# First transform of batch 0 ahead of the mixing stage, that of batch 1 within it

## The diff under test

Each round of `dft1` now holds one batch only, its two partition halves being two halves of the round. Eight rounds of batch 0 come first; `dft1` of batch 1's rounds stands in steps 1 to 8 of mixing, ahead of `mix(i)`, and its copies at the end of those steps on ScalarE and VectorE. Two PSUM banks go to these rounds, so the sums of `mix` have one bank each, where there were two taken in turn. SyncE issues the later loads of x, and the tables, behind waits for earlier ones; loads of `w1` start after `dft2(0)` and come in another order. The mixing weights are split in parts. Cut to its core:

```diff
 K1 = (N1 + 1) // 2
 DC = DIM // P
 IDLE_PASSES = 7
-ROUNDS, RCH = 16, P // 16
-X_RANGES = ((0, 1), (1, 2), (2, 4), (4, 6), (6, 9), (9, 12), (12, 14), (14, 15), (15, 16))
+ROUNDS, RCH, HALVES = 8, 8, 2
+X_RANGES = ((0, 1), (1, 2), (2, 4), (4, 6), (6, 7), (7, 8)), ((0, 2), (2, 4), (4, 6), (6, 8))
 F_SPLIT, F_PARTS = 19, ((0, 4), (4, 10), (10, 19), (19, 24))
 TOKENS = BATCH * SEQ
 HALF = K1
 WCH = 512
 NWCH = WCOLS // WCH
 HALF_CH = WCH // 2
+W_ORDER = [*range(3, 11), *range(3), *range(11, NWCH)]
+W_MIXING = 2 * 11
 PCOLS = WCOLS // PAIRS

 CLASSIC = 2
...
-
-        def pa_bank(i):
-            return 7 if i % 2 else 2
-
-
-        def pb_bank(i):
-            return 6 if i % 2 else 3
+        def u_of(n, half):
+            b, t = divmod(n, ROUNDS)
+            at = (t * HALVES + half) * RCH
+            return u[:, b, :, :, at:at + RCH].rearrange("p k r n -> p (k r) n")
+
+
+        def round_bank(n, half):
+            return (2 * (n % 4) if n < ROUNDS else 6) + half
+
+
+        def u_bank(n, half):
+            return bank[:, round_bank(n, half), 0:RCH * 2 * K1].rearrange("p (n q) -> p q n", q=2 * K1)
+
+
+        PA_BANK, PB_BANK = 2, 3


         def x_slot(pair):
...
         @block.sync
         def _(sp):

-            def load_x(i):
-                at = slice(*X_RANGES[i])
-                sp.dma_start(xt[:, at, :, :, :], x[:, at, :, :, :]).then_inc(x_in[i], 16)
+            def load_x(b, i):
+                at = slice(*X_RANGES[b][i])
+                sp.dma_start(xt[b][:, at, :, :], x[b, at, :, :, :].rearrange("t c p n -> p t c n")).then_inc(x_in[b][i], 16)

             def load_f(i):
                 first, last = F_PARTS[i]
                 else:
                     sp.dma_start(f2[:, :, :, :], f[:, 1 + F_SPLIT:, :, :]).then_inc(f_in[i], 16)

-            for i in range(4):
-                load_x(i)
+            for i in range(3):
+                load_x(0, i)
             sp.dma_start(wraw[:, 0:2, :, :], w_mix).then_inc(w_in, 16)
-            for i in range(4, 7):
-                load_x(i)
+            load_x(0, 3)
             load_f(0)
-            for i in range(7, len(X_RANGES)):
-                load_x(i)
+            for i in range(4, 6):
+                sp.wait_ge(x_in[0][i - 2], 16)
+                load_x(0, i)
+            sp.wait_ge(x_in[0][4], 16)
             sp.dma_start(consts[:, :], cst).then_inc(consts_in, 16)
-            for i in range(1, len(F_PARTS)):
-                load_f(i)
+            sp.wait_ge(x_in[0][5], 16)
+            load_f(1)
+            load_x(1, 0)
+            sp.wait_ge(f_in[1], 16)
+            load_x(1, 1)
+            sp.wait_ge(x_in[1][0], 16)
+            load_f(2)
+            sp.wait_ge(x_in[1][1], 16)
+            load_x(1, 2)
+            sp.wait_ge(f_in[2], 16)
+            load_x(1, 3)
+            load_f(3)

             def load_w1(j):
                 sp.dma_start(w1f[:, j * WCH:(j + 1) * WCH], w_ff[j, :, :]).then_inc(w1_in[j], 16)
...

             for b in range(BATCH):
                 sp.dma_start(y_spill[b, :, :].rearrange("(s m) n -> s m n", s=K1)[:, P:GROUP * BLOCKS, :],
                              f[0:K1, 0:4, :, :].rearrange("s (q a) c m -> s q (a c m)", q=2)).then_inc(pad_in, 16)
-            for j in range(4):
+            sp.wait_ge(dft2_done, DC)
+            for j in W_ORDER[0:4]:
                 load_w1(j)
             for i in range(2):
                 sp.dma_start(c2s[i][:, :], c2[i, :, :]).then_inc(c2_in, 16)
                 if i >= 3:
                     read_v(i - 3)
                 if i + 4 < NWCH:
-                    load_w1(i + 4)
+                    load_w1(W_ORDER[i + 4])
             def spill(pair):
                 sp.wait_ge(plus_done, 2 * pair + 2)
...
                 pe.matmul(bank[:, 7, 0:P], idle[:, 0:P], idle[:, P:2 * P], start=True, stop=True)
             pe.wait_ge(c1_in, 16)

-            def dft1(t):
-                for n in range(RCH):
-                    for b in range(BATCH):
-                        rows = slice(b * N2, b * N2 + N1)
+            def dft1(n):
+                b, t = divmod(n, ROUNDS)
+                for i, (first, last) in enumerate(X_RANGES[b]):
+                    if t == first:
+                        pe.wait_ge(x_in[b][i], 16)
+                if n >= 4:
+                    done = n - 3 if n < ROUNDS else n
+                    pe.wait_ge(u_act, done)
+                    pe.wait_ge(u_dve, done)
+                for m in range(RCH):
+                    for half in range(HALVES):
+                        rows = slice(half * N2, half * N2 + N1)
                         for c in range(DC):
-                            mm = pe.matmul(bank[c * N2:(c + 1) * N2, 2 * (t % 4) + b, n * 2 * K1:(n + 1) * 2 * K1],
-                                           xt[rows, t, c, n, :], c1s[rows, :], start=True, stop=True)
-                            if n == RCH - 1:
-                                mm.then_inc(dft1_done[b], 1)
-
-            for t in range(ROUNDS):
-                for i, (first, last) in enumerate(X_RANGES):
-                    if t == first:
-                        pe.wait_ge(x_in[i], 16)
-                if t >= 4:
-                    pe.wait_ge(u_act, t - 3)
-                    pe.wait_ge(u_dve, t - 3)
-                dft1(t)
+                            mm = pe.matmul(bank[c * N2:(c + 1) * N2, round_bank(n, half), m * 2 * K1:(m + 1) * 2 * K1],
+                                           xt[b][rows, t, c, m * N2:(m + 1) * N2], c1s[rows, :], start=True, stop=True)
+                            if m == RCH - 1:
+                                mm.then_inc(dft1_done[half], 1)
+
+            for n in range(ROUNDS):
+                dft1(n)

             def dft2(i):
                 b, k = mixing(i)
...
             def mix(i):
                 par = i % 2
                 pe.wait_ge(sxh_ready, i + 1)
-                if i >= 2:
-                    pe.wait_ge(pa_taken, i - 1)
-                o = bank[:, pa_bank(i), 0:DIM]
+                if i >= 1:
+                    pe.wait_ge(pa_taken, i)
+                else:
+                    pe.wait_ge(wm_hi, 1)
+                    pe.wait_ge(wm_lo, 1)
+                o = bank[:, PA_BANK, 0:DIM]
                 for c in range(DC):
                     pe.matmul(o, sxh[par][:, c, :], wh[:, 0, c, :], start=(c == 0), stop=False)
                     pe.matmul(o, sxh[par][:, c, :], wl[:, 0, c, :], start=False, stop=False)
                 mm.then_inc(pa_done, 1)
                 pe.wait_ge(xrh_ready, i + 1)
                 pe.wait_ge(xrl_ready, i + 1)
-                if i >= 2:
-                    pe.wait_ge(z_ready, i - 1)
+                if i >= 1:
+                    pe.wait_ge(z_ready, i)
+                else:
+                    pe.wait_ge(wm_hi, 2)
+                    pe.wait_ge(wm_lo, 2)
+                    pe.wait_ge(wm_sum_lo, 1)
                 for part, w, q in ((0, 2, 1), (1, 1, 0)):
-                    o = bank[:, pb_bank(i), part * DIM:(part + 1) * DIM]
+                    o = bank[:, PB_BANK, part * DIM:(part + 1) * DIM]
                     for c in range(DC):
                         pe.matmul(o, xrh[par][:, c, q, :], wh[:, w, c, :], start=(c == 0), stop=False)
                         pe.matmul(o, xrh[par][:, c, q, :], wl[:, w, c, :], start=False, stop=False)
...
                     pe.wait_ge(xl_ready, t + 1)
                 if t == 0:
-                    pe.wait_ge(w_hi, 4 * p + 2)
-                    pe.wait_ge(w_lo, 4 * p + 2)
+                    pe.wait_ge(w_hi, max(4 * p + 2, W_MIXING))
+                    pe.wait_ge(w_lo, max(4 * p + 2, W_MIXING))
                 if G <= 1:
...
             pe.wait_ge(u_act, ROUNDS)
             pe.wait_ge(u_dve, ROUNDS)
             dft2(0)
-            pe.wait_ge(wm_hi, 1)
-            pe.wait_ge(wm_lo, 1)
             for i in range(MIX):
+                if i + 1 == KP:
+                    pe.wait_ge(u_act, 2 * ROUNDS)
+                    pe.wait_ge(u_dve, 2 * ROUNDS)
                 if i + 1 < MIX:
                     dft2(i + 1)
                 if i >= 2:
                     idft2(i - 2)
+                if 1 <= i <= ROUNDS:
+                    dft1(ROUNDS + i - 1)
                 mix(i)
             idft2(LAST - 1)
             pe.wait_ge(c2_in, 16 * 2)
             pe.wait_ge(v_in[0], 16 * KP)
             unit_idft1(0)
             unit_idft1(1)
-            pe.wait_ge(z_ready, LAST)
-            for i in range(2, 5):
+            pe.wait_ge(pa_taken, MIX)
+            unit_idft1(2)
+            pe.wait_ge(z_ready, MIX)
+            for i in range(3, 5):
                 unit_idft1(i)
             idft2(LAST)
             for i in range(5, GROUPS):
...
             act.wait_ge(const_set, 1)
             act.activation(sine_table[:, :], half_pi[:, :], ACT.Sin)

-            def copy_u(t):
-                act.wait_ge(dft1_done[0], DC * (t + 1))
-                act.activation(u_of(0, t), u_bank(0, t), ACT.Copy).then_inc(u_act, 1)
```

(81 more changed lines are left out.)

## What the kernel has to compute

```python
def _attn_ref(x, w_r, w_i, b_r, b_i):            # x: 2 x 3008 x 256, w_r and w_i: 256 x 256
    X = np.fft.rfft(x, axis=1)
    Yr = Xr @ w_r - Xi @ w_i + b_r
    Yi = Xr @ w_i + Xi @ w_r + b_i
    Yr = np.sign(Yr) * np.maximum(np.abs(Yr) - 0.01, 0.0)   # Yi the same
    return np.fft.irfft(Yr + 1j * Yi, n=3008, axis=1)

def reference(...):                              # 6016 tokens of 256, hidden width 2048
    x = _attn_ref(...).reshape(6016, 256)
    h = x @ w_in;  x = (h * np.cos(h)) @ w_out                        # first feed-forward layer
    h = x @ w_in2; return (h * np.clip(h + 3.0, 0.0, 6.0) / 6.0) @ w_out2   # second
```

## Where the time went without the edit

| what | value |
|---|---|
| median of 3 runs | 1147.1 us (1145.99 to 1147.77) |
| the profiled execution: its own time, its span | 1147.02 us, 1145.2 us |
| busy in the span: TensorE, VectorE, ScalarE, GpSimd | 1127.5, 795.9, 856.8, 774.6 us |
| granted TensorE clock, mean | 1.00 |
| TensorE's share of the chain that ended last | 97% |
| `dft1`: recorded passes, busy | 1024, 29.5 us |
| DMA in 20 to 30 us: share, rate | 1.02, 404 GB/s |
| DMA in 40 to 50 us: share, rate | 0.01, 2 GB/s |

### Its profile

The page is one execution under the profiler, slowest core; times in us unless marked ns, Lnnn a source line. Parts: engine busy times, 40 slices in busy tenths (PEclk is TensorE's granted clock), DMA queues, the critical chain, the costliest instruction groups (busy, mean ns, idle before and its releaser), DMA issues.

```text
span 1145.2 us, 19011 instructions
## 1 busy us (share of the span) xinstructions
PE 1127.5 (98%) x6694; PEld 963.5 (84%) x6694; DVE 795.9 (69%) x1128; ACT 856.8 (75%) x1471; POOL 774.6 (68%) x645
## 2 busy tenths in 40 slices
PE   7899999999999999999999999999999999999998
PEld 6799999888888888888888888888888888888898
DVE  1399856878888888888888887656555555555544
ACT  2377767778888888888889988767677677676665
POOL 0166677886868758768668999957657558557554
PEclk9999999999999999999999999999999999999999
DMA  9255456001010020020021120110100200100100
GB/s 381 78 152 173 130 190 220 23 1 56 1 49 26 1 74 1 1 74 1 1 93 56 56 93 0 37 38 1 46 29 1 74 1 1 70 1 1 37 1 33
DMA packets 37877, 65.79 MB, mean 57 GB/s; under 512 B 3208, under 2 KB 19944, under 8 KB 37144
## 3 DMA queue, kind: packets, MB, share of 16 engines
q1 hardware_dynamic: 37640, 64.56, 16.5%
q10 hardware_dynamic: 144, 0.02, 0.0%
HBM read 40.20 MB, written 24.48 MB: 56 GB/s over the span
## 4 chain that ended last, share of the span: by engine, by line
PE 97%; issue 1%; DVE 1%; DMA 0%; ACT 0%; POOL 0%; DVEq 0%
PE banks L740 41%; PE banks L718 36%; PE banks L676 3%; PE banks L696 3%; PE banks L562 3%; PE banks L586 2%; PE banks L647 2%; PE banks L632 1%; PE banks L611 1%; PE banks L612 1%; PE banks L614 1%; PE banks L598 1%; PE banks L602 0%; PE banks L599 0%; DMA c1s<-in_c 0%
## 5 line engine op out<-in xcount | busy, mean ns | idle before, releaser
L1604 POOL TENSOR_TENSOR gb_lo<-gb,gbh 128x512 fp32r<-128x512 f32 (+1 forms) x352 | 467.4, 1339 | 261.7 <-ACT gbh L1099 259.2
L1099 ACT ACTIVATE gbh<-gb 128x512 fp32r<-128x512 f32 (+1 forms) x352 | 218.8, 622 | 72.7 <-DVE gb L1340 59.3
L740 PE MATMUL banks<-gb_lo,w1h 128*128 128x512 f32 (+1 forms) x704 | 272.4, 387 | 0.0
L740 PE MATMUL banks<-gbh,w_lo 128*128 128x512 f32 (+1 forms) x704 | 272.4, 387 | 0.0
L740 PE MATMUL banks<-gbh,w1h 128*128 128x512 f32 (+1 forms) x704 | 272.4, 387 | 0.0
L1340 DVE SCALAR_TENSOR_TENSOR gb<-gb,banks 128x512 f32<-128x512 f32 (+1 forms) x144 | 97.0, 674 | 134.4 <-ACT gb L1092 134.4
L740 PEld LDWEIGHTS banks<-gb_lo,w1h 128*128 128x128 f32 x704 | 132.2, 188 | 26.0
L740 PEld LDWEIGHTS banks<-gbh,w1h 128*128 128x128 f32 x704 | 132.1, 188 | 25.8
L740 PEld LDWEIGHTS banks<-gbh,w_lo 128*128 128x128 f32 x704 | 132.1, 188 | 25.7
L1086 ACT ACTIVATE gb<-gb,half_pi 128x512 f32<-128x512 f32 x160 | 115.2, 720 | 33.7 <-DVE gb L1327 33.1
L718 PE MATMUL banks<-th,sh 128*128 128x512 f32 (+1 forms) x352 | 136.5, 388 | 0.0
(11 more groups left out here) (135 smaller groups left out, 2136.1 us busy)
## 6 DMA issues: line engine op xcount, KB each, us to landing
t<-x_spill SPq DMA_DIRECT2D x20, 512.0 KB, 4.8
w<-in_w_ff SPq DMA_DIRECT2D x32, 256.0 KB, 3.8
v<-y_spill SPq DMA_DIRECT2D x24, 260.0 KB
y_spill<-y SPq DMA_DIRECT2D x24, 256.0 KB, 2.2
x_spill<-yt SPq DMA_DIRECT2D x10, 512.0 KB, 3.5
out_y<-yt SPq DMA_DIRECT2D x10, 512.0 KB, 3.8
x_spill<-xs SPq DMA_DIRECT2D x10, 470.0 KB, 4.2
xt<-in_x SPq DMA_DIRECT2D x3, 1024.0 KB, 10.0
```

The source lines that it names most:

```text
L740: mm = pe.matmul(bank[:, y_bank(tile) + c, 0:w], wt[:, at:at + P], a[:, 0:w], start=(p == 0 and e == 0 and n == 0), stop=(p == PAIRS - 1 a ...
L1099: act.activation(gbh[n % RING_H][:, 0:w], gb[n % RING_G][:, 0:w], ACT.Copy).then_inc(b_gh, 1)
L1604: pool.tensor_tensor(gbl[n % RING_G][:, 0:w], gb[n % RING_G][:, 0:w], gbh[n % RING_H][:, 0:w].bitcast(fp32), ALU.subtract).then_inc(b_gl, 1)
```

## Timing with the edit

New time over old: 0.9909, so faster.

| | before | changed |
|---|---|---|
| median | 1146.62 us (4 runs, 1145.99 to 1147.77) | 1135.78 us (4 runs, 1135.18 to 1138.50) |
| ratio, with its 95% interval | | 0.9909 (0.9891 to 0.9927) |
| span of the profiled execution | 1145.2 us | 1133.3 us |
| first pass of the second transform | 44.60 us | 24.03 us |
| first and last mixing product start | 50.89, 146.55 us | 30.31, 134.65 us |

A forecast was written before the change was run, and what follows sets the result against it. The change acts at the kernel's start; from about 160 us on TensorE stays the limit, unchanged. The sum was 1147.1 - 21.7 + 8.0 + 2.0 = 1135.4 us, range 1129 to 1143.

The forecast's parts named there:

- the earlier start: Start of the kernel: mixing begins near 22.9 us, after eight rounds of batch 0 instead of sixteen, 21.7 us earlier.
- the cost within mixing: Mixing steps: eight moved rounds at about 1.0 us each add 8.0 us to TensorE; VectorE is not the limit.
- the extra for waits: ScalarE's first work on feed-forward weights, now loaded last, and stops while loads still run: 2 us added.
- The stops in the middle of rounds: First transform: stops such as the 2.73 us put down to issue don't look like waits for x; left unchanged.
- Single banks for the mixing sums: Mixing: the sums' banks, single now, are emptied during the transforms in between; no time added for them.
- The strongest way to a slower kernel: Mixing: narrow passes keep TensorE slow for eight steps, 7.8 instead of 4.15 us each, giving 1156.6 us; slower 0.07.

## Review

### Why the prediction was right, and the steps of it that were not

The main cause of the gain is the place of eight of the sixteen rounds of the first transform. With them moved, the first mixing product starts 20.6 us earlier and the eight steps after it take 8.7 us more; that leaves 11.9 us, by which the profiled spans differ. With nothing but these rounds put back ahead of mixing, in the changed kernel, that product started at 52.41 us instead of 30.31, the eight steps took 33.20 us instead of 42.91, and the kernel took 1147.61 us, as long as before.

The rounds cost more ahead of mixing, 22.1 us in that kernel, for two reasons. Their passes take 15.3 us there, at the slow pace of the start (127 passes in 3.66 us), and 8 x 1.08 = 8.6 us within mixing, at the fast one (64 passes in 1.08 us). And ahead of mixing TensorE also stands still between them, for x or in stops down to issue, some 7 us; within mixing it never waited for x.

The prediction had this mechanism right. That its total came within 0.4 us of the measured median is luck: the earlier start (21.7 us for 20.6), the cost within mixing (8.0 for 8.6) and the extra for waits (2.0 for nothing in the sum) were all off and made up for each other.

- *Mixing starts 21.7 us earlier, since the copy of the eighth round was over at 22.75 us.* It started 20.6 us earlier, so the number nearly held, but this step of the prediction failed. The copy at 22.19 us was the seventh's. VectorE's copies in the kernel before are these, with that at 22.19 us left out:

```profile
7.09 0.56 DVE L1210 COPY u<-banks 128x384 f32<-128x384 f32 x1 [5.92 <-PE banks L562]
8.79 0.56 DVE L1210 COPY u<-banks 128x384 f32<-128x384 f32 x1 [1.15 <-PE banks L562]
10.66 0.56 DVE L1210 COPY u<-banks 128x384 f32<-128x384 f32 x1 [1.31 <-PE banks L562]
14.05 0.56 DVE L1210 COPY u<-banks 128x384 f32<-128x384 f32 x1 [2.83 <-PE banks L562]
15.76 0.56 DVE L1210 COPY u<-banks 128x384 f32<-128x384 f32 x1 [1.15 <-PE banks L562]
20.49 0.56 DVE L1210 COPY u<-banks 128x384 f32<-128x384 f32 x1 [4.17 <-PE banks L562]
...
26.63 0.56 DVE L1210 COPY u<-banks 128x384 f32<-128x384 f32 x1 [3.88 <-PE banks L562]
```

  The eighth ends at 27.19 us. Rightly counted, the sum would have been 1147.1 - 17.3 + 8.0 + 2.0 = 1139.8 us, still in the range of 1129 to 1143.
- *The stops in the middle of rounds stay as they are.* This step failed too, and it covered the wrong count. Without the waits between loads the changed kernel had stops of 2.58 and 2.75 us, began its second transform at 27.97 us, close to what the right count gives, and took 1138.90 us. With the waits the stops were 1.15 and 1.11 us, the second transform began at 24.03 us and the kernel took 1135.78 us. So of the 10.8 us between the medians, about 7.8 are the order and 3.1 the pacing of the loads; the 3.1 rest on four runs of each kernel, whose ranges just meet (at 1138.5 us). Pacing alone, in the kernel before, was worth little: 1145.19 us against 1146.67, with the second transform at 44.77 us instead of 44.60. All sixteen rounds still had to come first there, and the stop that went early came back late.
- *Eight rounds cost 1.0 us each within mixing, since the second transform's passes had fallen from 2.08 to 1.16 us; TensorE is the limit, VectorE is not.* Right: 5.22 us a step instead of 4.15, and a round is 1.08 us. With the passes of those rounds doubled a clean step took 6.16 us, and in the changed kernel VectorE was busy for 14.89 of 20 us against 18.23 before.
- *Single banks for the mixing sums cost nothing.* Right: with all rounds ahead of mixing and single banks each step again took 4.15 us.
- *2 us for ScalarE's wait for feed-forward weights and for stops.* Too much by about 2 us. ScalarE did wait, for 3.77 us, but TensorE had work in hand and its step grew from 5.22 to 5.98 us, 0.76 us. As much came back in the first two steps: they were 0.55 and 0.16 us shorter than the steps before plus 1.08 us each. In the first of them TensorE reached its fast pace sooner after the product's start, at 32.8 us, 2.5 us into mixing, where it had been about 3.8 us into it before.
- *The strongest way to a slower kernel: TensorE stays at its slow pace for all eight steps, 1156.6 us.* This did not happen; the granted clock was 1.00 from 35 us on. But the danger is real at one place: with the passes of the moved rounds doubled, TensorE stopped for 3.33 us early in mixing while the DMA engines were busy for all of the time (share 1.05), the granted clock fell to 0.50, and that step took 12.15 us. The Trainium skill, page "TensorE: Matmul & The Clock Gate", Part 1, says that throttled is the default state and that activity releases it; the trace agrees: the clock was 0.50 after that stop and 1.00 again in the steady work from 47 us on, with 2.08 and 1.16 us for the second transform's passes of a step.

### What to carry to other kernels

Ask of work at the start of a kernel whether all of it must be done before the next stage can begin: what half of the data allows may start at once, and the rest costs its bare TensorE time (here 1.08 us a round) where TensorE runs at its full clock and its loads have landed. Load order has to follow. Try pacing apart from the order: here it was worth about 3.1 us with eight rounds ahead of mixing and 1.5 us with sixteen. Count instances in a timeline from the first one; a sum whose total is right can hide a count that is off by one.

### What the runs showed of the hardware

- Stops of TensorE that no data explains. In the first transform they came after 209 passes or a multiple of 127 more, each pass with its weight load, whichever way the loads were issued. While the DMA engines' share was near 1.0 most of them lasted 1.05 to 2.75 us, and the one in mixing, with doubled passes, 3.33 us; with the share at 0.2 to 0.4 they lasted 0.3 us or less. The share alone doesn't give the length: one stop took 2.14 us at a share of 0.50 and one 0.20 us at 1.05, and the stop after 463 passes took 1.11 us in the changed kernel and 0.19 us in the one that differs from it only in later passes. The profile's queue of instructions moves 0.88 MB in 54 packets, 16 KB each, and has 4 packets more (58) where 512 recorded passes were added. I read the stops as instructions that arrive late behind data. This was not tried by itself and is not shown. The Trainium skill, page "Runtime: NRT & Kernel Launch", section "Instruction fetch mechanics", says that the sequencer fetches 256 instructions at a time through a DMA queue of its own, and 127 matmuls with their weight loads are 254. It also says that crossing such a boundary is "mostly hidden"; if these stops are such crossings, they were not hidden here, with up to 2.75 us each while loads ran at some 400 GB/s.
- The granted clock of the records can mislead at the start. The page of before gives 1.00 throughout, yet the second transform's sixteen passes took 2.08 us at 44.60 us, the very time that they took in the changed kernel at a recorded 0.50, and 1.16 us later on. Durations of equal instructions tell the level (1.2 or 2.4 GHz) where the record doesn't.
- In the profiled execution of the changed kernel the first 128 passes of the first transform ran fast (2.40 us, where before it was 3.66 us for 127), then a wait of 1.72 us for x followed; in the other profiled executions they ran slow. So two executions of the same start need not run at the same clock. Here it bought little, since x came no sooner: the passes went on at 9.07 us. After a slow start with the same paced loads, in the kernel with doubled passes in mixing, they went on at 9.61 us, and the second transform began at 23.25 us, even before the changed kernel's 24.03.
